# Seven block products in place of eight in the first layer of experts 1 to 7

### What is the reference?

```python
def _moe_ref(x, w_gate, w_noise, noise, w1, w2):       # x [2304, 512], w1 [8, 512, 1024], w2 [8, 1024, 512]
    ...
    for e in range(E):
        for k in range(2):
            mask = top2[:, k] == e
            ...
            h = np.maximum(x[mask] @ w1[e], 0.0)
            out[mask] += top2_w[mask, k, None] * (h @ w2[e])
    return out.astype(np.float32)

def _moe2_ref(x, w_in, w_out, alpha):                  # w_in [512, 2048], w_out [2048, 512]
    h = x @ w_in
    g = np.maximum(h, 0.0) + alpha * np.minimum(h, 0.0)
    return (g @ w_out).astype(np.float32)

def reference(**kwargs):
    ...
    attn_out = _attn_ref(**attn_kwargs)
    ...
    x = _moe_ref(x=x, **moe_kwargs)
    return _moe2_ref(x=x, **moe2_kwargs)
```

### Which lines change?

Expert 0 is computed as before. For experts 1 to 7 the first layer goes in four steps (`QE`), each a pair of 128-wide hidden blocks over all five tiles at once. The contraction, the pair of hidden blocks and the two halves of every token tile (64 rows each, 320 columns for five tiles) make two-by-two blocks, and seven products of six matmuls each replace eight. Sums of weight blocks are made on GpSimd, sums of token blocks on VectorE, both are split into high and low parts, and VectorE adds the seven products together in three PSUM banks, with a copy of product 1 made by ScalarE. The second layer of a pair is laid between the products of the next pair. The weights go through three slots of pairs in place of two whole regions, and the chunks of the last stage's weights follow in the same ring of two staging buffers. The rows of two tiles of the last expert are left to the end of its steps.

```diff
+        XC = PT * P // 2
+        plain = words(0, RAW)
+        ex_x = ([cut(79, C, 3 * P), cut(85, C, 2 * P)], [cut(89, C, 3 * P), cut(95, C, 2 * P)])
+        ml_x = ([cut(64, C, 3 * P), cut(79, C, 2 * P)], [cut(70, C, 3 * P), cut(83, C, 2 * P)])
+        h_hi = cut(100, 4, UT[0] * P)
+        h_lo = cut(106, 4, UT[0] * P)
+        x_parts = [cut_a(0, 2, 7, 2, XC), cut(44, 2, 7, 2, XC)]
+        w2_slots = [cut(at, 2, 2, DM) for at in (0, 22, 79)]
+        w1_slots = [cut(at + 8, 2, 7, 2, P) for at in (0, 22, 79)]
+        w2_slots.append(cut(30, 2, 2, DM))
+        h_slots = [cut_a(36, 2, 2, PT * P), cut_a(46, 2, 2, PT * P), cut(102, 2, 2, PT * P), cut_a(24, 2, 2, PT * P)]
+        p1_copy, p1_6, p1_6_5, p1_6_7 = (region_a_words[:, 56 * KB + n * XC:56 * KB + n * XC + XC] for n in range(4))
+        x_words = [shaped(region_a_words, 0, (2, 7, 2, XC)), words(44, 2, 7, 2, XC)]
...
+        QE = FS1 // 2
+        Q = (E - 1) * QE
+        QL = Q - QE
+        NEXT_AT = {FS1 + 1 + t: t for t in range(PT)}
+        PRODUCTS = {1: (0, 0), 2: (1, 1), 3: (6, 2), 4: (2, 6), 5: (3, 3), 6: (4, 4), 7: (5, 5)}
+        KEPT_TILES = range(UT[0], PT)
+        PRODUCT_ORDER = (1, 2, 6, 5, 7, 4, 3)
+        chunks = [("w1", 0), ("w1", 1), ("w2", 0)]
+        for q in range(Q):
+            chunks += [(kind, n) for kind, n in (("w2", q + 1), ("w1", q + 2)) if n < Q]
+            chunks += [("in", n) for n in {Q - 2: (0,), Q - 1: (1, 2)}.get(q, ())]
+        EARLY_CHUNKS = len(chunks)
...
-                units(ex, 0, 2 * EPB, FS1, ex_tiles, False)
-                with eng.Fori(1, E // EPB - 1) as i:
-                    units(ex, i, 2 * EPB, FS1, ex_tiles, False)
-                units(ex, E // EPB - 1, 2 * EPB, FS1, ex_tiles, True)
+                units(ex, 0, 2, FS1, ex_tiles, True)
...
+        PART_BANKS = (2, 1, 2, 0)
+        PARTS = ((0, 0), (1, 1), (1, 0), (0, 1))
...
+            def turn_next(n, bank):
+                e, t = 1 + n // PT, n % PT
+                pe.wait_ge(ex["gathered"][t], 16 * (e + 1))
+                dst = banks[bank].rearrange("p (c n) -> p c n", c=C)
+                for cc in range(C):
+                    mm = pe.transpose(dst[:, cc, :], rows_in[:, t, cc * P:cc * P + P], ident[:, :])
+                mm.then_inc(next_turned, 1)
...
+            def product(q, n, bank):
+                weights, x = w1_slots[q % 3], x_parts[expert_of(q) % 2]
+                of_w, of_x = PRODUCTS[n]
+                dst = banks[bank][:, 0:XC]
+                for k in range(2):
+                    for a, b in ((0, 0), (0, 1), (1, 0)):
+                        mm = pe.matmul(dst, weights[:, a, of_w, k, :], x[:, b, of_x, k, :], start=(k == a == b == 0), stop=(k == a == 1))
+                mm.then_inc(product_done, 1)
+            def add_rows(m, f, t):
+                p = m % QE
+                if p == 0 and f == 0:
+                    pe.wait_ge(ex["y_evac"], PT * (expert_of(m) - 1) + t + 1)
+                h, weights = h_slots[m % 2 if m < QL else m - QL], w2_slots[m % 3 if m < Q - 1 else 3]
+                cols = slice(t * P, t * P + P)
+                y = y_ps[:, t, :]
+                pe.matmul(y, h[:, 0, f, cols], weights[:, 0, f, :], start=(p == 0 and f == 0), stop=False)
+                pe.matmul(y, h[:, 0, f, cols], weights[:, 1, f, :], start=False, stop=False)
+                pe.matmul(y, h[:, 1, f, cols], weights[:, 0, f, :], start=False, stop=(p == QE - 1 and f == 1)).then_inc(rows_summed, 1)
+            def step(q):
+                e, p = expert_of(q), q % QE
+                rows = second_steps(q)
+                def add(count):
+                    for m, f, t in rows[:count]:
+                        add_rows(m, f, t)
+                    del rows[:count]
+                pe.wait_ge(w_lo, chunk_no["w1", q] + 1)
+                if p == 0:
+                    pe.wait_ge(next_lo, PT * e)
+                if q == 0:
+                    pe.wait_ge(ex["h_lo"], 2 * FS1 - 1)
+                wait(pe, part_lo, 4 * q)
+                product(q, 1, 0)
+                product(q, 2, 2)
+                if q > 0:
+                    pe.wait_ge(w_lo, chunk_no["w2", q - 1] + 1)
+                if q == 0:
+                    second_layer(ex, 0, 2 * FS1 - 2, FS1, body_steps(ex), ex_tiles)
+                add(1)
+                pe.wait_ge(p1_copied, q + 1)
+                product(q, 6, 0)
+                if q == 0:
+                    second_layer(ex, 0, 2 * FS1 - 1, FS1, body_steps(ex), ex_tiles)
+                pe.wait_ge(next_read, turned_by(q))
+                product(q, 5, 1)
+                add(2 if q <= QL else 1)
+                pe.wait_ge(middle_summed, 3 * q + 1)
+                product(q, 7, 0)
+                add(2)
+                pe.wait_ge(part_lo, 4 * q + 1)
+                product(q, 4, 2)
+                pe.wait_ge(middle_summed, 3 * q + 3)
+                product(q, 3, 0)
+                add(1)
+                if e < E - 1:
+                    pe.wait_ge(part_lo, 4 * q + 2)
+                    turn_next(PT * e + p, 1)
+                add(len(rows))
+                if e < E - 1 and p == QE - 1:
+                    pe.wait_ge(next_read, PT * e + p + 1)
+                    turn_next(PT * e + PT - 1, 1)
+            def last_steps():
+                pe.wait_ge(w_lo, chunk_no["w2", Q - 1] + 1)
+                pe.wait_ge(part_lo, 4 * Q)
+                for t in range(UT[0]):
+                    for f in range(2):
+                        add_rows(Q - 1, f, t)
+                for t in KEPT_TILES:
+                    for m in range(QL, Q):
+                        if t == PT - 1 and m == Q - 1:
+                            turn_tile(ml, 0, 0)
+                        for f in range(2):
+                            add_rows(m, f, t)
+                for t in range(1, EARLY):
+                    turn_tile(ml, t, t)
 
...
+                    if ph is ex and c in NEXT_AT:
+                        n = NEXT_AT[c]
+                        if n == 0:
+                            pe.wait_ge(ex["x_lo"], PT)
+                        wait(pe, next_read, n)
+                        turn_next(n, 2)
...
+            def first_weights_hi(n):
+                k = chunk_no["w1", n]
+                act.wait_ge(staged[k % RING], (k // RING + 1) * 16)
+                src = stage[:, k % RING, :].rearrange("p (c f) -> p c f", c=C)
+                wait(act, product_done, 7 * (n - 2))
+                if n == 2:
+                    act.wait_ge(ex["h_ready"], 2 * FS1)
+                high = w1_slots[n % 3][:, 0]
+                act.activation(high[:, 0:2].rearrange("p m k f -> p (m k) f"), src[:, :, 0:P], ACT.Copy).then_inc(w_hi, 1)
+                act.activation(high[:, 2], src[:, 2:4, P:2 * P], ACT.Copy).then_inc(w_hi, 1)
+            def weight_sums_hi(n):
+                act.wait_ge(w_summed, 4 * n + 4)
+                act.activation(w1_slots[n % 3][:, 0, 3:7].rearrange("p m k f -> p (m k f)"),
+                               w1_words[n % 3][:, 1, 3:7].rearrange("p m k f -> p (m k f)"), ACT.Copy).then_inc(w_hi, 1)
+            def next_own_hi(n, bank):
+                e, t = 1 + n // PT, n % PT
+                cols = slice(t * P // 2, t * P // 2 + P // 2)
+                high = x_parts[e % 2][:, 0]
+                turned = banks[bank].rearrange("p (c n) -> p c n", c=C)
+                act.wait_ge(next_turned, n + 1)
+                wait(act, product_done, 7 * (QE * (e - 2)))
+                act.activation(x_words[e % 2][:, 1, 0, :, cols], turned[:, 0:2, P // 2:P], ACT.Copy).then_inc(next_hi, 1)
+                act.activation(high[:, 0:2, :, cols].rearrange("p m k n -> p (m k) n"), turned[:, :, 0:P // 2], ACT.Copy).then_inc(next_hi, 1)
+                act.activation(high[:, 2, :, cols], turned[:, 2:4, P // 2:P], ACT.Copy).then_inc(next_hi, 1)
+            def next_sums_hi(n):
+                e, t = 1 + n // PT, n % PT
+                cols = slice(t * P // 2, t * P // 2 + P // 2)
+                act.wait_ge(next_summed, 4 * n + 4)
+                act.activation(x_parts[e % 2][:, 0, 3:7, :, cols].rearrange("p m k n -> p (m k) n"),
+                               x_words[e % 2][:, 1, 3:7, :, cols].rearrange("p m k n -> p (m k) n"), ACT.Copy).then_inc(next_hi, 1)
...
+            def copy_rows(e, t):
+                act.wait_ge(rows_summed, 2 * PT * (QE * e - 1) + PT + t + 1)
+                act.wait_ge(ex["stored"][0 if t < UT[0] else 1], 16 * e)
+                act.activation(rows_out[:, t, :], y_ps[:, t, :], ACT.Copy).then_inc(ex["y_evac"], 1)
+                if t in (UT[0] - 1, PT - 1):
+                    act.wait_ge(ex["y_evac"], PT * e + t + 1)
+                    store_expert(e, 0 if t < UT[0] else 1)
...
+            def part_high(q, n):
+                f, a = PARTS[n]
+                bank = PART_BANKS[n]
+                act.wait_ge(part_summed, 4 * q + n + 1)
```

(175 more changed lines are left out.)

336 lines of the change are left out of this document (197 added, 139 removed).

### What did one profiled run look like?

How to read it: one execution, slowest core, us unless ns; L and a number is a source line. 1 busy time by engine, 2 the same in 40 slices (tenths; PEclk the granted TensorE clock), 3 DMA queues, 4 the chain that set the end, 5 groups by cost and what they waited for, 6 DMA issues and landing times.

```text
span 1276.3 us, 20214 instructions
## 1 busy us (share of the span) xinstructions
PE 1233.1 (97%) x7666; PEld 1128.8 (88%) x7666; DVE 624.1 (49%) x1254; ACT 531.0 (42%) x953; POOL 570.7 (45%) x411
## 2 busy tenths in 40 slices
PE   7999999999989999999999999999999999999998
PEld 6899999999868889999989998988999999899997
DVE  7888888888778112121212112125454536445443
ACT  6777787777752333233323334323221112112211
POOL 7999999999650635253343434444510101000000
PEclk8999999999989899999999999999999999999999
DMA  6545454544340433342434334353321102000000
GB/s 190 136 129 141 121 149 114 142 121 130 112 113 15 150 115 132 100 149 76 156 95 135 122 101 140 100 158 116 105 65 38 34 1 75 16 0 25 17 1 25
DMA packets 71408, 123.11 MB, mean 96 GB/s; under 512 B 11936, under 2 KB 30880, under 8 KB 71328
## 3 DMA queue, kind: packets, MB, share of 16 engines
q1 hardware_dynamic: 57856, 87.69, 24.0%
q0 software_dynamic: 6080, 19.93, 4.9%
q10 hardware_dynamic: 7392, 14.42, 3.0%
HBM read 82.43 MB, written 19.92 MB: 80 GB/s over the span
## 4 chain that ended last, share of the span: by engine, by line
PE 83%; POOL 6%; ACT 5%; DVE 3%; issue 2%; DMA 1%; ACTq 0%; DVEq 0%
PE h_ps L772 32%; PE y_ps L789 11%; PE y_ps L790 10%; PE y_ps L791 10%; PE o_acc L628 6%; POOL probs_lo L1476 3%; PE ring L579 2%; PE ring L592 2%; PE ring L580 2%; PE ring L593 2%; PE t_ps L750 2%; ACT probs_hi L888 1%; ACT qk_parts L896 1%; POOL region_a L1486 1%; ACT probs L880 1%
## 5 line engine op out<-in xcount | busy, mean ns | idle before, releaser
L772 PE MATMUL h_ps<-x_hi,region_a 128*128 128x384 f32 (+1 forms) x1408 | 338.8, 313 | 3.7 <-DVE x_lo L1368 3.7
L772 PEld LDWEIGHTS h_ps<-x_hi,region_a 128*128 128x128 f32 x1408 | 244.0, 189 | 9.4 <-DVE x_lo L1368 4.3
L1476 POOL TENSOR_TENSOR probs_lo<-probs,probs_hi 128x576 fp32r<-128x576 f32 x160 | 226.7, 1426 | 41.4 <-ACT probs_hi L888 41.2
L772 PE MATMUL h_ps<-x_lo,region_a 128*128 128x384 f32 (+1 forms) x704 | 218.7, 311 | 0.0
L1378 DVE SCALAR_TENSOR_TENSOR h_lo<-h_ps,h_hi 128x256 fp32r<-128x256 f32 (+1 forms) x128 | 62.6, 490 | 302.1 <-ACT h_hi L993 302.1
L996 ACT ACTIVATE h_hi<-act_out 128x384 fp32r<-128x384 f32 (+1 forms) x112 | 53.7, 480 | 305.9 <-DVE act_out L1389 305.9
L789 PE MATMUL y_ps<-region_b,h_hi 128*128 128x512 f32 x436 | 172.5, 396 | 1.5 <-DVE h_lo L1395 1.5
L791 PE MATMUL y_ps<-region_b,h_lo 128*128 128x512 f32 x436 | 170.8, 392 | 0.0
L790 PE MATMUL y_ps<-region_b,h_hi 128*128 128x512 f32 x436 | 170.8, 392 | 0.0
L1462 POOL TENSOR_TENSOR region_b<-stage,region_b 128x1024 fp32r<-128x1024 f32 x40 | 95.8, 2398 | 141.2 <-ACT region_b L869 141.1
L993 ACT ACTIVATE h_hi<-h_ps 128x256 fp32r<-128x256 f32 (+1 forms) x128 | 55.8, 437 | 237.7 <-PE h_ps L772 233.4
(11 more groups left out here) (241 smaller groups left out, 2408.2 us busy)
## 6 DMA issues: line engine op xcount, KB each, us to landing
stage<-in_moe_w SPq DMA_DIRECT2D x56, 512.0 KB, 3.7
qk_parts<-qk_parts SPq DMA_DIRECT2D x120, 160.0 KB, 2.5
qk_raw<-in_qk SPq DMA_DIRECT2D x32, 320.0 KB, 3.4
expert_rows<-rows_out ACTq DMA_DIRECT2D x8, 768.0 KB, 3.8
v_nat<-in_v SPq DMA_DIRECT2D x16, 320.0 KB, 3.3
early<-in_moe_w SPq DMA_DIRECT2D x16, 256.0 KB, 4.3
x_rows<-stage SPq DMA_DIRECT2D x16, 256.0 KB, 3.0
expert_rows<-rows_out ACTq DMA_DIRECT2D x8, 512.0 KB, 2.8
```

What stands on the lines that cost most here:

```text
L772: mm = pe.matmul(h_ps[:, c % 2, 0:width], wt, x[kind][:, cc, :], start=(n == 0), stop=(n == 3 * C - 1))
L1476: pool.tensor_tensor(probs_lo[:, m % 4, :], probs[:, m % 4, :], probs_hi[:, m % 4, :].bitcast(F32), ALU.subtract).then_inc(lo_done, 1)
```

### How long did it take before?

| | |
|---|---|
| median of three runs | 1276.79 us |
| span of the profiled execution | 1276.3 us |
| TensorE matmuls busy | 1233.1 us (97%) |
| weight loads of TensorE busy | 1128.8 us (88%) |
| VectorE, ScalarE, GpSimd busy | 624.1, 531.0, 570.7 us |
| TensorE, 460 to 860 us | 400 of 400 us busy, granted clock 1.00 |
| VectorE, ScalarE, GpSimd, 620 to 700 us | 16.2, 26.7, 31.3 of 80 us busy |

### What was expected?

TensorE was taken to bound the kernel from expert 1 on. The sum 1276.8 - 24.5 + 32 + 14 + 3 gave 1301 us, put a little lower at 1298 us as likeliest, between 1277 and 1314.

### Did it help?

Run time went up by 3.8%.

The changed kernel takes 1325.34 us (median of four runs, 1324.07 to 1326.24) against 1277.26 us before on the same chip. The ratio is 1.0379, with a 95% interval from 1.0365 to 1.0394: 48 us slower, where 21 us slower was forecast and 1314 us was the end of the range. The profiled execution has a span of 1322.3 us, 46.0 us over that of before.

The account below looks back on a forecast made before the run.

Parts of the forecast that it names:

- the mechanism named: Experts 1 to 7: some of the work added on VectorE and ScalarE becomes a wait of TensorE, which bounds the kernel.
- Seven products save 3.5 us an expert, 24.5 us in all: First layer, experts 1 to 7: 168 matmuls of 320 columns, 24.5 us an expert, replace 28 us of matmuls.
- 5.3 us of waiting at each handover from one expert to the next, 32 us: End of each fourth pair: TensorE waits 4.6 us for the fifth tile's chain and 0.7 for the fourth tile, six times.
- The fourth tile: At each handover: 0.7 us of TensorE waiting for the fourth token tile before the fifth, within the 5.3 us.
- 2.4 us of waiting behind the row copies, 14 us: Each new expert: five row copies of 598 ns on ScalarE delay the copy of product 1; 2.4 us, six times.
- 3 us at the entry from expert 0: Handover from expert 0 to the new steps: it may cost 3 us.
- The forecast's lower alternative of 1267 us: Turning chain overlaps better, 2.5 us a handover, no wait for row copies: 1267 us; chance of faster 0.15.
- Nothing for the clock: Matmuls behind the waits in experts 1 to 7: the sum has no term for a lower TensorE clock.
- Nothing for the two ends of the stage: Expert 1 and the stretch from expert 7 to the last stage: the sum has no term for extra waiting there.

### Why was the prediction wrong?

The direction was right and the mechanism named was the one that decided; the size was not. Slower by 21 us was forecast, and it was 48 us. The main cause of the outcome: TensorE, which had had work without a gap, now waits twice for each new expert, 3.5 us for the sums of the fifth token tile and 2.4 us for a copy that ScalarE makes late, and its matmuls run at half clock for some microseconds behind ten of these twelve waits. With both waits taken out by reordering alone, and nothing else changed, the kernel took 1278.9 us in place of 1325.3; the kernel before the change took 1276.2 us in the same series.

- *Seven products save 3.5 us an expert, 24.5 us in all.* Right for a step, and not seen whole. The 320-column matmuls came every 147 ns (146 was interpolated), and a step without a wait took 13.52 us, so four steps and the extra tile make 54.5 us against 58.1 us before. With both waits taken out an expert took 56.3 us, two waits of 0.6 us still in it, and over the seven experts TensorE's matmul time fell by 18 to 19 us (410 to 391 or 390) at a mean clock of 0.99.
- *5.3 us of waiting at each handover from one expert to the next, 32 us.* Right in place and cause, too long: six waits of 3.5 us, 21.3 us in all. The small VectorE operations followed each other every 0.2 to 0.3 us, and the low part of 512 columns took 0.69 us, where the estimate had leaned on 0.97 us for 384. That figure was a mean and no typical time: of its eight instructions six took 0.55 us, and two took 2.32 and 2.13 us. The fourth tile was not waited for at all. The list of waits names GpSimd's weight parts for these 21.3 us. With the fifth tile turned ahead of the last second-layer matmuls, 3.2 us earlier in its step, TensorE started before that GpSimd instruction had begun, and the wait was 0.63 us: it was the tile.
- *2.4 us of waiting behind the row copies, 14 us.* Right in sum: 14.1 us in six waits, five of about 2.4 us behind the new row copies and one of 2.0 us behind the last rows of expert 0. With the new copies laid behind the copy of product 1 the five were gone and the kernel took 1307.3 us.
- *3 us at the entry from expert 0.* About right: that part of the program took 6.7 us longer in the profile of the changed kernel (granted clock 0.91), and 2.5 to 3.4 us longer in the profiles of the four experiments (0.95 to 0.97), whose code up to there is nearly the same. The forecast's lower alternative of 1267 us left these 3 us out; with them it is 1270 us.
- *Nothing for the clock.* This is the step that failed: the term that was missing. The sum took each wait at its own length and everything behind it at full speed. In the profile the granted clock was 0.50 (1.2 GHz) for 4.9 us behind a handover, and the matmuls there took about twice their time. With the waits filled by matmuls whose results are thrown away, the clock behind them was 1.00, and the kernel was 18 us faster, 1307.1 us, though it did 37 us more matmul work; the own matmuls of the stage of experts 1 to 7 took 390 us instead of 407. So the low clock cost 17 us in the stage. The Trainium skill ("TensorE: Matmul & The Clock Gate", What's actually happening) says that the low clock is the default state and that activity releases it; this trace agrees, with 0.50 behind a wait of 3.54 us and 1.00 behind the same place once it was filled, though behind two of the six waits of that length the clock stayed at 1.00.
- *Nothing for the two ends of the stage.* A smaller omission. From the start of expert 7 to the last stage's first matmul the changed kernel took 69 us, where the kernel before had taken 62.6. With both waits out the middle experts took 56.3 us each, 1.8 less than before, yet expert 1 took 58.7 us and the stretch from expert 7 on 69.7 us, and the whole came out 0.2% above the kernel before. The idle time of TensorE beside the two kinds of wait, 6.5 us more than before in the changed kernel, lies in expert 1 and behind the start of expert 7. I did not separate the two ends by a run of their own.

By sums of the two profiles: in the stage of experts 1 to 7 the idle time of TensorE grew from 1.5 to 43.4 us, 42 us more; the matmuls went from 410 to 390 us at nearly full clock, and the low clock put 17 us back. That is 39 us of the 46 us between the two spans; the entry from expert 0 is most of the rest. Against the forecast the errors partly cancel: the two waits came to 35.4 us where 46 were counted, and without that luck the missing clock would have shown still more.

### What carries over to other kernels?

When a change removes work from an engine that has no gap, first follow the longest dependent chain that must now end before its next instruction can start: here 3.5 us of matmuls were saved for each expert, and two waits for each cost more. Price a wait of TensorE as its length plus what the matmuls behind it lose at the low clock; here that added about half to 35 us, summed over twelve waits of which two lost nothing. And before believing who released an engine, look at what ended just before it started: the list of waits named GpSimd, and VectorE's last subtraction had ended 0.1 us before the matmul.

### What did the runs show of the hardware?

The clock fell behind waits shorter than I had thought of, but not every time. In the changed kernel the mean granted clock over 4.9 us was 0.65 behind each of the six waits of 1.97 to 2.66 us; with only the fifth tile turned earlier, a wait of 2.37 us was followed by a window of 4.9 us at 1.00 at a point of the program where the changed kernel had 0.65, and others of the same length in that run by slower matmuls (twelve took 2.02 us behind one and 2.37 us behind another). The same holds for the six waits of 3.49 to 3.60 us in the changed kernel: the clock over 4.9 us was 0.50 behind two, 0.65 behind two, and 1.00 behind the other two, both of 3.54 us:

```profile
713.05:717.95 4.90, 4.90 (x30) 4.68 (x31) 1.90 (x4) 1.82 (x3) 2.49 (x3) 1.00 0.75 214
839.52:844.42 4.90, 4.89 (x30) 4.68 (x31) 1.89 (x4) 1.82 (x3) 0.81 (x1) 1.00 0.34 109
```

The first of these had as much DMA traffic beside it (214 GB/s) as a window at 0.50 behind another wait of 3.54 us (217 GB/s), so the traffic alone doesn't decide. Waits of 0.6 us were followed by matmuls at full speed wherever I looked. What decides whether the clock falls behind a wait of 2 to 3.6 us these runs do not show.
